# The program's block closed without GpSimd's drain

## The diff under test

```diff
         expert_raw_in = [sem(f"expert_raw_in{i}") for i in range(NCH)]
-        block = ctx.enter_context(nc.Block())
+        block = ctx.enter_context(nc.Block(no_gpsimd_drain=True))
```

## What the kernel has to compute

```python
p_packed = sm_attn(p, k, v)            # (8, 8, 32, 64)
x = sm_attn(q, p_packed, p_packed)     # (8, 8, 576, 64) -> (4608, 512)

h = x @ w_in                           # (4608, 1024)
solu = h * softmax(h)
ln = (solu - mean(solu)) / sqrt(var(solu) + 1e-6) * g_ln
x = ln @ w_out                         # (4608, 512)

logits = x @ w_gate                    # (4608, 8)
e = argmax(logits); g = softmax(logits)[e]
out[i] = g[i] * (relu(x[i] @ w1[e[i]]) @ w2[e[i]])
```

## Where the time went without the edit

| | |
|---|---|
| median of 3 runs | 1009.71 us |
| lowest, highest | 1009.66, 1009.94 us |
| span of the profiled execution | 1003.3 us |
| TensorE matmuls busy | 965.8 us (96% of the span) |
| VectorE busy | 499.9 us (50%) |
| ScalarE busy | 408.1 us (41%) |
| GpSimd busy | 279.4 us (28%) |
| mean granted clock of TensorE | 0.988 |

### One profiled run, no edit

One profiled execution on the slowest core, in us unless ns is written; L12 is line 12 of the kernel. 1 busy time (PEld: TensorE's weight loads), 2 busy tenths in 40 slices (PEclk: granted clock), 3 DMA queues, 4 the chain that ended last, 5 costly groups with the idle time before them and its releaser, 6 DMA issues.

```text
span 1003.3 us, 20565 instructions
## 1 busy us (share of the span) xinstructions
PE 965.8 (96%) x5984; PEld 826.4 (82%) x5985; DVE 499.9 (50%) x1229; ACT 408.1 (41%) x735; POOL 279.4 (28%) x638
## 2 busy tenths in 40 slices
PE   5879999999999999999999999999999999999994
PEld 3558888888888988899997788888888888888883
DVE  2755676665676667666737622252352623422221
ACT  4545555554555545454542522252332524222221
POOL 4242222222333322355551211121121221311111
PEclk9989999999999999999999999999999999999998
DMA  9502332232223311611026711142161511111110
GB/s 350 178 1 85 96 95 85 95 96 77 82 65 95 102 37 43 211 47 47 26 64 207 297 42 42 42 159 92 42 209 42 200 51 42 52 42 42 42 42 32
DMA packets 64762, 92.67 MB, mean 92 GB/s; under 512 B 42944, under 2 KB 45120, under 8 KB 64704
## 3 DMA queue, kind: packets, MB, share of 16 engines
q1 hardware_dynamic: 55008, 60.91, 18.7%
q0 software_dynamic: 9120, 29.97, 8.8%
q10 hardware_dynamic: 576, 1.05, 0.4%
HBM read 70.37 MB, written 21.54 MB: 92 GB/s over the span
## 4 chain that ended last, share of the span: by engine, by line
PE 89%; DMA 2%; DVE 2%; ACT 2%; issue 2%; SPq 1%; ACTq 1%; DVEq 0%; POOL 0%; POOLq 0%
PE ps L1603 19%; PE ps L1494 19%; PE ps L1680 19%; PE ps L1501 8%; PE ps L1565 7%; PE ps L1574 4%; PE ps L1536 3%; PE ps L1487 2%; PE ps L1467 2%; PE ps L1442 2%; DMA raw_e<-w_exp 1%; PE ps L1451 1%; DMA qb<-q_t 1%; PE ps L1401 1%; DMA kb<-k_t 1%
## 5 line engine op out<-in xcount | busy, mean ns | idle before, releaser
L1603 PE MATMUL ps<-w_out,zr 128*128 128x264 f32 (+1 forms) x1728 | 231.9, 287 | 0.0
L1603 PEld LDWEIGHTS ps<-w_out,zr 128*128 128x128 f32 x1728 | 217.3, 188 | 14.4 <-issue 11.4
L1494 PE MATMUL ps<-W,xr 128*128 (+1 forms) x912 | 218.0, 394 | 0.9 <-DVE xr L1123 0.9
L1680 PE MATMUL ps<-W,zr 128*128 (+1 forms) x912 | 217.3, 394 | 0.4 <-ACT zr L868 0.4
L1494 PEld LDWEIGHTS ps<-W,xr 128*128 128x128 f32 x912 | 168.2, 188 | 34.8 <-issue 1.1
L1680 PEld LDWEIGHTS ps<-W,zr 128*128 128x128 f32 x912 | 168.4, 188 | 34.2 <-issue 0.7
L1123 DVE TENSOR_TENSOR xr<-ps,xr 128x512 fp32r<-128x512 f32 x39 | 26.9, 691 | 167.4 <-ACT xr L780 167.3
L862 ACT ACTIVATE hbuf<-ps 128x1024 f32<-128x1024 f32 x38 | 39.0, 1027 | 168.5 <-PE ps L1494 161.1
L485 POOL TENSOR_TENSOR small<-half 128x1 f32<-128x1 f32 x78 | 18.2, 234 | 310.8 <-DVE yb L1236 190.7
L868 ACT ACTIVATE zr<-ps 128x512 fp32r<-128x512 f32 x76 | 41.2, 593 | 146.1 <-PE ps L1501 146.1
L489 POOL TENSOR_TENSOR sbuf<-sbuf,msum 128x256 f32<-128x256 f32 x36 | 22.3, 618 | 223.5 <-DVE msum L1028 223.5
(11 more groups left out here) (220 smaller groups left out, 1284.0 us busy)
## 6 DMA issues: line engine op xcount, KB each, us to landing
raw_e<-w_exp SPq DMA_DIRECT2D x48, 512.0 KB, 5.7
qb<-y_sorted POOLq DMA_DIRECT2D x40, 257.0 KB, 3.0
vb<-v_t SPq DMA_DIRECT2D x16, 640.0 KB, 5.5
kb<-k_t SPq DMA_DIRECT2D x16, 576.0 KB, 4.3
qb<-q_t SPq DMA_DIRECT2D x144, 64.0 KB, 3.0
raw_in<-w_moe SPq DMA_DIRECT2D x4, 512.0 KB, 9.6
raw_out<-w_moe SPq DMA_DIRECT2D x4, 512.0 KB, 14.8
y_sorted<-pad SPq DMA_DIRECT2D x4, 257.0 KB, 5.5
```

Source lines behind the costliest of these rows:

```text
L1494: mm = nc.tensor.matmul(dst, lhs[:, a, k * P:(k + 1) * P], rhs(b, cols), start=(first and n == 0), stop=(last and n == 2))
L1603: mm = nc.tensor.matmul(ps[:, 4 + c, 0:cols], zr[:, a, k * P:(k + 1) * P], w_out[:, b, k, c, 0:cols], start=(n == 0), stop=(n == 3 * KF - 1))
L1680: mm = nc.tensor.matmul(y_ps, zr[:, a, k * P:(k + 1) * P], of(b, KD * F + k * D), start=(n == 0), stop=(n == 3 * KF - 1))
```

## A guess before measuring

The prediction took only the chain at the program's end to matter, from last matmul through eviction to GpSimd's last scatter and drain. Removing some 5 us of drain gave 1004.7 us, range 1003.0 to 1009.8 us.

## Timing with the edit

New time over old: 0.9914, so faster.

| | before | after |
|---|---|---|
| median of 4 runs | 1009.68 us | 999.89 us |
| lowest, highest | 1009.21, 1009.94 us | 999.27, 1003.03 us |
| span of the profiled execution | 1003.3 us | 1001.3 us |
| last scatter issued (in the profiled execution) | 993.76 us | 998.14 us |
| from that scatter's landing to the span's end | 6.78 us | 0.39 us |

The ratio of the times is 0.9914, 95% interval [0.9896, 0.9932]: 9.8 us less, with an interval of some 7 to 10.5 us.

A forecast was written before the change was run, and what follows sets the result against it.

The forecast's parts named there:

- The prediction's path at the end: Kernel's end: last matmul, eviction at 991.20 us, GpSimd's last scatter issued at 993.76 us; TensorE has nothing left there.
- The upper bound for the drain: End of program: 6.45 us, the 6.74 us showing nothing after landing but 0.29 us taken for the meeting.
- some 5 us: GpSimd's drain at the block's end: its predicted size, which led to 1004.7 us.
- other fixed costs of one or two microseconds: Program's end: costs other than the drain, one or two microseconds, for which the prediction stepped back from its bound.
- That the drain would cost nearly nothing: Program's end: last scatter already waited for, idle end belongs to something that stays; 1009.6 us, better than one in three.
- the way to a slower kernel: Program's end: runtime must wait for an undrained GpSimd and repeats the work less well; about 1012 us, slower 0.03.

## Review

### Why the prediction had the side but not the size

**The main cause.** GpSimd's drain at the end of the block took 6.365 us, alone on the path to the end and begun only when the last rows had landed, and the change removes it. The stretch from the last rows' landing to the span's end fell from 6.78 us to 0.39 us. With a drain written by hand at the end of GpSimd's body the changed kernel was back at the time of the kernel before on the same chip (1010.17 against 1009.84 us, ratio 1.0005, interval 0.9982 to 1.0029), and with 6.15 us of multiplications in its place as well (1009.62 us, ratio 0.9993, 0.9972 to 1.0014). The other form of the block's end may add 0.18 us, by which the time above the span differs. That is some 6.6 us out of about 1008, a ratio of 0.9935.

**What was right.** The prediction's path at the end was read as it is: last eviction, last scatter, 2.8 us to landing, and then 6.74 us in which nothing shows (6.78 by the records). That the drain stands alone on this path held too. The upper bound for the drain was 6.45 us: all of the 6.74 us but 0.29 us, an idle time of GpSimd at the program's start that was taken for the meeting at its end. It was nearly the truth, in part by luck, since no row had tied the one to the other; what stays at the end is 0.39 us.

**The term that was mis-sized.** The prediction stepped back from that bound to "some 5 us" for the drain and so to 1004.7 us, for "other fixed costs of one or two microseconds" at the program's end; no row stood behind them. In that stretch there are none: with the drain gone, everything between landing and the end of the span takes 0.39 us. The drain measured 6.365 us, so it was put some 1.4 us too low.

**The step that failed more.** The range began at 1003.0 us, only 0.26 us below the 1003.26 us that the bound gives, and the changed kernel took 999.89 us. So the prediction put the spread of the body's length at nearly nothing: it took the 1009.71 us of three runs, which agreed within 0.3 us, as the kernel's time. It is not known to that. In later comparisons on two chips the same kernel took 1006.0 to 1015.5 us (19 runs) and 1005.3 to 1008.4 us (11 runs). Two comparisons of the change gave 9.8 us and 5.2 us, on either side of 6.6 us; the interval of the first, 0.9896 to 0.9932, just misses 0.9935, and that of the second, 0.9931 to 0.9963, holds it. The rest of the first gain, some 3 us, was not shown to come from the change; with the drain written back by hand it did not show, where 3 us would have made the ratio about 0.997 and not 1.0005. The likelier account, which is argued and not shown for those very runs, is that the four runs of before had long bodies: the changed kernel took 999.89 and 1001.31 us in the two comparisons, the kernel before 1009.68 and 1006.50 us, and the body's length varies by more than that. The last scatter was issued at 993.76 and 1002.35 us in two traces that keep the block's drain, with nothing changed ahead of that scatter, and at 998.14, 997.41, 998.73 and 998.93 us in four that do not.

Where such a difference arises can be seen in the traces of the kernel before and of the changed kernel, whose bodies are the same; the changed kernel's last scatter came 4.4 us later there. Ahead of the loop over the experts TensorE waits once for rows read back from `y_sorted`. The waits of TensorE from 530 us on, before (engine, line, what it waited for: us in all, times, longest):

```profile
PE ps L1501 <- DMA qb<-y_sorted: 1.8, 1, 1.8
```

After:

```profile
PE ps L1501 <- DMA qb<-y_sorted: 3.1, 1, 3.1
```

In the changed kernel TensorE's granted clock was 0.5, the lower of the two levels that the trace shows (0.5 and 1.0), behind that wait, from 554.6 to 558.0 us, and in the kernel before it stayed at 1.0 there. The stretch from 551 to 570 us (from and to, length, busy us and instructions of PE, PEld, DVE, ACT and POOL, mean granted clock, DMA share, GB/s; the clock is 1.00 before and 0.91 after), before:

```profile
551.00:570.00 19.00, 18.08 (x90) 14.91 (x91) 14.60 (x18) 11.75 (x15) 5.34 (x12) 1.00 0.93 352
```

After:

```profile
551.00:570.00 19.00, 16.13 (x72) 13.32 (x73) 10.78 (x13) 10.65 (x13) 4.05 (x10) 0.91 0.75 271
```

Until 541 us the changed kernel was 1.5 us late, from 570 us on 4.4 us, and it stayed so to the end. The wait is for a transfer, and it fell out otherwise in other runs of the same change: when the change was run again, the wait was 1.4 us and the clock stayed at full rate in that stretch:

```profile
PE ps L1501 <- DMA qb<-y_sorted: 1.4, 1, 1.4
```

Yet that run's last scatter, at 997.41 us, also came 3.7 us later than in the trace of before. It was late from the start: its first scatter of rows to `y_sorted` was issued at 96.33 us, against 92.83 us before and 94.25 us in the changed kernel's first trace. So the body's length varies at more than one place, and one trace of each kernel says little of it.

**The rivals.** That the drain would cost nearly nothing, because the kernel has already waited for its last scatter, had better than one chance in three, and it fell. The drain does not price the waiting: with 6.2 us of other work between landing and drain it was still 6365 ns long. Its length went with what GpSimd had issued before: 0.05 us with nothing issued since the last drain, about 0.15 us behind one transfer, 3.26 us behind 39, 6.18 us behind 75 and 6.365 us behind all 114. That a missing drain would make the end of the program longer, which was the way to a slower kernel, did not happen either: the time above the span was 1.7 us without the block's drain and 1.9 us with it. The 1012 us named for it lie 2.3 us above the time of before, and no row stood behind these 2.3 us.

### What to carry to other kernels

Where GpSimd issues many transfers and its body already waits for each of them by semaphore, the drain at a block's end can still be the longest piece of the tail: here, behind 114 transfers, it was 6.365 of the 6.78 us between the last landing and the end of the span. Look for it in that stretch, in the raw records where the timeline has no row, and, as an estimate from this one kernel, take the whole of the stretch but a few tenths as the drain's, where no row speaks for other work (here 6.78 us went down to 0.39 us). The option was tried here only with a body that ends with waits for its own transfers; what it does to another, no run shows. And before a range is given for a change of half a per cent, ask how far apart the same kernel's runs lie in other sessions and on other chips: three runs that agree say little of it.

### What the runs showed of the hardware

In the kernel before, a drain of GpSimd took 0.17 us at the program's start, 0.12 us of it until the memsets ahead of it ended, and 6.365 us at its end, behind 114 transfers that had all landed. At the block's end SyncE's drain took 13 ns and GpSimd's 6365 ns: in this program the time of one engine's drain says nothing of another's.

The price per transfer was not steady: 84 ns for 39 transfers, 82 ns for 75, 56 ns for 114. Behind 113, with the newest one just starting, a drain took 10.4 us and ended 7.6 us after that one's landing, against 6.4 us of work behind 114 that had landed. What the drain does with a transfer that is long done, and what keeps it at 6.365 us for 114, stays open.
